# An mLSTM mixer in front of two expert layers: the mixer written as straight code, its output gates requested on ScalarE's queue, two other requests of SP moved by a tile

## The chip, the cores and the metric

One Trainium2 chip, one of its NeuronCores. The metric is the time of one execution on the device in microseconds (us). Engines: TensorE (PE; its weight loads are PEld), VectorE (DVE), ScalarE (ACT), GpSimd (POOL) and SyncE (SP), which here only issues transfers. Each engine runs its own instruction stream in order; semaphores tie the streams together.

## The reference

Three stages in float32. The first is a recurrence with gates over 768 steps, for 4 batches of 8 heads of width 40:

```python
m_new = np.maximum(f_gate[:, :, t] + m, i_gate[:, :, t])
f_stab = np.exp(f_gate[:, :, t] + m - m_new)
i_stab = np.exp(i_gate[:, :, t] - m_new)
C = f_stab * C + i_stab * np.einsum('bhd,bhe->bhde', vt, kt)
n = f_stab * n + i_stab * kt
h_tilde = np.einsum('bhde,bhe->bhd', C, qt)
denom = np.maximum(np.abs((n * qt).sum(-1)), 1.0)
y[:, :, t] = sigmoid(o_gate[:, :, t]) * h_tilde / denom
```

Its output, 3072 tokens of width 320, goes through a routed layer of 8 experts (`w_gate`, `w1`, `w2`; each expert takes 384 tokens in the order of the scores) and then a dense layer with an ELU-like function (`w_in`, `w_out`). The change lies in the first stage alone.

## The kernel before

**Mixer (to about 165 us).** The recurrence is computed in tiles of 128 steps with all 8 heads: 6 tiles (`NCH`) for each of 4 batches (`B`), so 24 (`G`), numbered g = 6 b + c. Buffers of a tile are kept three times (`RING` = 3, u = g % 3). For a tile TensorE makes the products of exponents (`exponents`, L724), transposes `k` and `q` (`gather_in`, L695 and L700), and works on the tile before it: the part carried by the state (`carried`, L769), the state's addend from weighted keys and values (`addend`, L751), the products with the values (`products`, L782); then the output of two tiles before is transposed (`rows_to_columns`, L789), and the scores `k` times `q` are made (`scores`, L735). In every third tile (u = 2) it also makes the router's logits of three tiles (`gate_three`, L809) and turns them (`gate_turned`, L814), which needs ScalarE's copy `by_expert`.

ScalarE per tile: tanh of the output gates (`out_gate`, L624, reads `o_in`), copies `kT` and `qT`, the two exponentials `W` (L654), in a tile with u = 2 the upper part of a weight piece (`split_hi`, L1048) and `by_expert` (L661), then the copy `xT` (L639). GpSimd weights the keys, masks `W`, scales the state and makes the lower part of a weight piece. VectorE multiplies scores by `W`, sums and divides, and from the second batch on also runs, in tiles c = 2 to 4, a piece of the routing for the batch before (`choose_start`, `choose_keys`, `first_compare`).

**The loop.** The first batch is written out; batches 1 to 3 run in a hardware loop (`eng.Fori(1, B)` in `tiles`, L192) on every engine. Waits inside it compare with registers.

**Transfers.** SP issues nearly all of them, in the order of its program, and an issue can only start when the one before it is through. A tile's inputs `k`, `q`, `o_gate` and `v` are 128 x 8 x 40 floats each (160 KB in runs of 160 bytes). SP works in slots, one for each tile g, and in slot g it asks for what tile g + 3 needs: `turn` waits until GpSimd and TensorE have used tile g's `k` and `q` and ScalarE its output gates, and loads `k`, `q` and `o_in`; in two of six slots four small loads of exponents' rows follow (`load_exponents`, L268 and L269, from `part_rows` in DRAM: a half of a batch, three tiles); `finished` stores tile g - 2's output; `next_values` loads the values of tile g + 2. Slots with g % 3 = 2 end with a piece of `w_in` (`weights`, four loads, L1033 and L1036), which waits until GpSimd is through with the piece before. Piece i is used by ScalarE in tile 3 i + 2, all in one staging buffer.

Of the kernel before, what the change touches and what calls it, by code (L numbers as in the profile page):

```python
# [24 lines left out]
def build(nc, q, k, v, i_gate, f_gate, o_gate, w_gate, w1, w2, w_in, w_out, out):  # L25
# [17 lines left out]
    with ExitStack() as ctx, ExitStack() as mixer:  # L43
# [160 lines left out]
        def before_it(b, c, n):  # L204

            return None if peeled(b) and b * NCH + c < n else (b, c - n)

# [8 lines left out]

        def peeled(g):
            return isinstance(g, int)

        FIRST_STEPS, HALF_STEPS = 3, 10  # L220
# [4 lines left out]
        def own_half(b, c):  # L225

            return peeled(b) and b == 0 and c == RING

        def three_beside(g, u):
            return u == RING - 1 and not (peeled(g) and g < RING)  # L230

# [13 lines left out]
        def _(sp):  # L245
# [42 lines left out]
            def weights(i):  # L288

                if not (peeled(i) and i < 1):  # L290
# [16 lines left out]
            def finished(gp, u):  # L307
                sp.wait_ge(y_ok, gp + 1)
                store(gp, u)

            def next_values(gp, b, c, u):
                sp.wait_ge(h_pe, gp + 1)
                load_values(b, c, u)

            for j in range(NCH - RING):
                turn(j, (0, j), 0, RING + j, j % RING)
                if j == 0:
# [3 lines left out]
                if j > 1:  # L321
                    finished(j - 2, j - 2)
                if j > 0:
                    next_values(j - 1, 0, RING + j - 1, j - 1)
                if j == RING - 1:
                    weights(1)
            with sp.Fori(1, B) as b:
                for c in range(NCH):
                    g = b * NCH + c - RING
                    turn(g, before_it(b, c, RING), b, c, c % RING)  # L330
                    if c in (0, RING - 1):
                        sp.wait_ge(e_pe, g * 2 + 2)
                        sp.sem_inc(sync_turn_mixer)
# [5 lines left out]
            next_values(G - RING - 1, B - 1, NCH - 1, (NCH - 1) % RING)  # L339
            for j in range(G - RING - 2, G):  # L340
                finished(j, j % RING)
            for u in range(RING):
# [3 lines left out]
        def _(pool):  # L346
# [36 lines left out]
            def body(b, c):  # L383
# [25 lines left out]
                if peeled(b) and c == 2:  # L409
                    tables.early_by_gpsimd()  # L410
# [5 lines left out]
        def _(dve):  # L416
# [74 lines left out]
            def finish(b, c):  # L491

                g, u, i = tile_of(b, c)
                dve.wait_ge(fin_step, g * 6 + 2)
                nq = num[:, :, :, D:V1].rearrange("p n r o -> p (n r o)")
                nc.vector.tensor_scalar(den[:], nq, -2.0, 2.0, ALU.mult, ALU.max).then_inc(fin_step, 1)

                dve.wait_ge(th_ok, g + 1)
                nc.vector.scalar_tensor_tensor(out=yn[:], in0=o_th[u][:], scalar=1.0, in1=num[:, :, :, 0:D].rearrange("p n r d -> p (n r) d"),
                                               op0=ALU.add, op1=ALU.mult).then_inc(fin_step, 1)  # L500
                dve.wait_ge(fin_step, g * 6 + 3)
                nc.vector.scalar_tensor_tensor(out=den[:], in0=nq, scalar=2.0, in1=den[:],
                                               op0=ALU.mult, op1=ALU.max).then_inc(fin_step, 1)
# [3 lines left out]
                if not (peeled(g) and g < RING):  # L507
# [29 lines left out]
            def body(b, c):  # L537
# [15 lines left out]
                if last:  # L553
                    finish(*last)
                if peeled(b) and b == 0 and c == 0:
                    low_parts(1)
                if peeled(b):
                    if c == 4:
# [25 lines left out]
        def _(act):  # L584
# [35 lines left out]
            def out_gate(g, u, i):  # L620
                act.wait_ge(out_gates_in[u], (i + 1) * 16)
                if not (peeled(g) and g < RING):
# [18 lines left out]
            def body(b, c):  # L641
                g, u, i = tile_of(b, c)
                if not (peeled(g) and g < 2):
                    out_gate(g, u, i)
# [3 lines left out]
                nc.scalar.copy(qT[u][:], pTQ).then_inc(qt_ok, 1)  # L648
                if peeled(g) and g == 1:
# [12 lines left out]
                if not (peeled(g) and g < 2):  # L662
                    transposed(g - 2, (u - 2) % RING)
                if peeled(b) and b == 0 and c == 1:
                    by_token(1)
# [6 lines left out]
        def _(pe):  # L672
# [14 lines left out]
            def gather_in(b, c):  # L687
# [8 lines left out]
                ins.then_inc(kt_pe, 1)  # L696
                if not (peeled(g) and g < 3):
                    pe.wait_ge(xt_ok, g - 2)
# [14 lines left out]
            def exponents(b, c):  # L713
# [3 lines left out]
                if c % RING == 0:  # L717
                    pe.wait_ge(exp_in[half], b * EXPONENTS + (EXPONENTS if half else FIRST_EXPONENTS))
                if peeled(g) and g < 1:
                    pe.wait_ge(columns_in, 32)  # L720
                for par, rows in enumerate(HALVES):
                    if not (peeled(g) and g < 1):
                        pe.wait_ge(w_ok, g * 2 - 1 + par)
# [3 lines left out]
            def scores(g, u):  # L727
                pe.wait_ge(qt_ok, g + 1)
                pe.wait_ge(kt_ok, g + 1)
                if not (peeled(g) and g < 1):  # L730
                    pe.wait_ge(p_ok, g * 2)
# [23 lines left out]
            def carried(b, c):  # L755
# [3 lines left out]
                g, u, i = tile_of(b, c)  # L759
                if not (peeled(g) and g < 1):  # L760
                    pe.wait_ge(fin_step, g * 6 - 4)
                if peeled(g) and g == 1:
                    pe.wait_ge(cols_step, 6)
# [8 lines left out]
            def products(b, c):  # L772

                g, u, i = tile_of(b, c)
                if not (peeled(g) and g < 1):
                    pe.wait_ge(fin_step, g * 6 - 4)
# [23 lines left out]
            def gate_three(b, c):  # L800

                g, u, i = tile_of(b, c)
                pe.wait_ge(xt_ok, g - RING + 1)
                if peeled(g) and g < 2 * RING:
                    pe.wait_ge(wg_in, 48)
# [10 lines left out]
            def body(b, c):  # L816
                g, u, i = tile_of(b, c)
                exponents(b, c)
                if not (peeled(g) and g < 1):
                    gather_in(b, c)  # L820
                last = before_it(b, c, 1)
                if last:
                    carried(*last)
                    if peeled(b) and b == 0 and c == 1:
                        warm(2)
                    addend(*last)
                if peeled(b) and b == 0 and c == 1:
                    warm(1)
# [4 lines left out]
                if three_beside(g, u):  # L833
                    gate_three(b, c)
                if not (peeled(g) and g < 2):
                    pe.wait_ge(qt_ok, g + 1)
# [1379 lines left out]
```

## Time and profile before

| what | us |
|---|---|
| median of 3 runs | 807.01 |
| lowest and highest run | 806.97 and 811.36 |
| the profiled execution's own time | 808.14 |
| its span in the trace | 806.4 |

Over the span TensorE is busy 95%, VectorE 65%, ScalarE 58%, GpSimd 49%. That share covers a mixer of 165 us and expert layers of 640 us with different limits. A row of a timeline is: start, duration, engine, line, operation, output and inputs, count, and in brackets the idle time of the engine ahead of it and what ended that. Rows of SP have a q behind the engine's name, and their duration is that of issuing. "PEclk" is TensorE's granted clock as a share of 2.4 GHz; 0.50 is its lower level, 1.2 GHz.

### The profile page before, as it was taken

To read this page: it belongs to the slowest core of one execution; us is meant where nothing else is said; L and a number is where in the kernel's file an instruction comes from. 1 tells how busy PE (TensorE), PEld (TensorE's weight loads), DVE (VectorE), ACT (ScalarE), POOL (GpSimd) and SP (SyncE) were. 2 spreads that over 40 slices of the span, in tenths; PEclk is the share of its full clock that TensorE was granted. 3 is DMA by queue.
4 is the path that set the end of the run, shared out by engine and by line. 5 is a ranking of instruction groups with operands and counts; after the bars stand their busy time and mean duration, and the time that the engine had idled before them with its cause. 6 is when DMAs were issued, how large, how long until landed. Compare 5 with 4: busy or idle time off the path is not lost.

```text
span 806.4 us, 19219 instructions
## 1 busy us (share of the span) xinstructions
PE 768.1 (95%) x6783; PEld 704.4 (87%) x6783; DVE 524.4 (65%) x1437; ACT 470.3 (58%) x1003; POOL 392.9 (49%) x468
## 2 busy tenths in 40 slices
PE   9978889899899999999999999999999999999995
PEld 8867778778689988999899999999998999999894
DVE  8867587868778758666864776486668656452441
ACT  7545556322338835872776288458727762893663
POOL 7545465544406841662456165517624661674243
PEclk9999999999999999999999999999999999999998
DMA  8979899634211221212021112112120212221000
GB/s 131 164 134 165 148 167 173 126 108 133 82 47 48 75 63 33 80 50 71 27 79 48 56 54 67 60 37 78 51 71 26 79 42 63 62 60 41 1 1 24
DMA packets 137766, 61.01 MB, mean 76 GB/s; under 512 B 104472, under 2 KB 135960, under 8 KB 137688
## 3 DMA queue, kind: packets, MB, share of 16 engines
q1 hardware_dynamic: 135208, 52.10, 29.8%
q0 software_dynamic: 2464, 7.89, 3.0%
q8 instruction: 45, 0.74, 0.4%
q14 instruction: 33, 0.27, 0.1%
q10 hardware_dynamic: 16, 0.01, 0.0%
HBM read 51.67 MB, written 8.26 MB: 74 GB/s over the span
## 4 chain that ended last, share of the span: by engine, by line
PE 64%; ACT 6%; DVE 4%; issue 2%; POOL 1%; DMA 1%; ACTq 0%; SPq 0%; POOLq 0%
PE bank L1971 7%; PE bank L2066 7%; PE bank L1972 7%; PE bank L1978 6%; PE bank L2068 6%; PE bank L2067 6%; PE bank L1980 3%; PE bank L1979 3%; PE bank L2024 3%; PE bank L2026 3%; PE bank L2025 3%; PE bank L1904 2%; PE bank L2012 2%; PE bank L2009 1%; ACT unit L1824 1%
## 5 line engine op out<-in xcount | busy, mean ns | idle before, releaser
L1363 POOL TENSOR_TENSOR gl_lo<-unit,gl_hi 128x384 fp32r<-128x384 f32 x128 | 130.4, 1019 | 267.0 <-ACT gl_hi L1840 266.8
L2066 PE MATMUL bank<-Wo_hi,gl_hi 128*128 128x320 f32 x384 | 124.8, 325 | 0.6 <-POOL gl_lo L1363 0.6
L2068 PE MATMUL bank<-Wo_hi,gl_lo 128*128 128x320 f32 x384 | 118.6, 309 | 0.0
L2067 PE MATMUL bank<-Wo_lo,gl_hi 128*128 128x320 f32 x384 | 118.3, 308 | 0.0
L1804 ACT ACTIVATE hid_hi<-bank 128x384 fp32r<-128x384 f32 x64 | 31.4, 491 | 130.7 <-PE bank L1980 130.7
L1638 DVE SCALAR_TENSOR_TENSOR unit<-bank,unit 128x384 f32<-128x384 f32 x104 | 57.8, 556 | 73.7 <-ACT bank L1833 73.7
L1821 ACT ACTIVATE unit<-bank 128x384 f32<-128x384 f32 x128 | 62.3, 487 | 48.4 <-PE bank L1980 39.3
L1971 PE MATMUL bank<-x_hi,Wi_hi 128*128 128x384 f32 x224 | 80.2, 358 | 2.4 <-DVE unit L1641 1.6
L1972 PE MATMUL bank<-x_hi,Wi_lo 128*128 128x384 f32 x224 | 75.8, 338 | 0.0
L2066 PEld LDWEIGHTS bank<-Wo_hi,gl_hi 128*128 128x128 f32 x384 | 72.5, 189 | 3.1 <-POOL gl_lo L1363 3.1
L1641 DVE TENSOR_TENSOR unit<-unit,bank 128x384 f32<-128x384 f32 x128 | 70.9, 554 | 4.4
L2067 PEld LDWEIGHTS bank<-Wo_lo,gl_hi 128*128 128x128 f32 x384 | 72.3, 188 | 0.0
L2068 PEld LDWEIGHTS bank<-Wo_hi,gl_lo 128*128 128x128 f32 x384 | 72.1, 188 | 0.0
L1621 DVE SCALAR_TENSOR_TENSOR hid_lo<-bank,hid_hi 128x384 fp32r<-128x384 f32 x64 | 35.4, 553 | 54.5 <-ACT hid_hi L1804 54.3
L1824 ACT ACTIVATE unit<-unit 128x384 f32<-128x384 f32 x128 | 67.3, 526 | 4.1
L1840 ACT CAST gl_hi<-unit 128x384 fp32r<-128x384 f32 x128 | 63.9, 499 | 3.9 <-DVE unit L1641 3.6
L398 POOL TENSOR_SCALAR_AFFINE_SELECT W<-W 128x512 f32<-128x512 f32 x48 | 33.2, 714 | 51.7 <-ACT W L654 51.7
L1978 PE MATMUL bank<-x_lo,Wi_hi 128*128 128x384 f32 x224 | 57.4, 337 | 0.0
L1833 ACT ACTIVATE bank<-unit 128x384 f32<-128x384 f32 x104 | 51.5, 495 | 3.0
L1070 POOL TENSOR_TENSOR W_split<-stage,W_split 128x512 fp32r<-128x512 f32 x32 | 41.7, 1304 | 10.0 <-ACT W_split L1050 9.9
L1971 PEld LDWEIGHTS bank<-x_hi,Wi_hi 128*128 128x128 f32 x224 | 42.1, 188 | 3.6 <-DVE unit L1641 3.6
L1971 PE MATMUL bank<-x_hi,W_hi 128*128 128x384 f32 x128 | 44.1, 344 | 0.2 <-ACT x_hi L1793 0.2
(303 smaller groups left out, 2053.2 us busy)
## 6 DMA issues: line engine op xcount, KB each, us to landing
stage<-in_moe_w_dram SPq DMA_DIRECT2D x32, 320.0 KB, 2.9
stage<-in_moe_w_dram SPq DMA_DIRECT2D x32, 256.0 KB, 2.6
stage<-in_moe_w_dram SPq DMA_DIRECT2D x96, 64.0 KB, 2.5
k_in<-in_k_dram SPq DMA_DIRECT2D x24, 160.0 KB, 3.6
q_in<-in_q_dram SPq DMA_DIRECT2D x24, 160.0 KB, 4.4
o_in<-in_o_gate_dram SPq DMA_DIRECT2D x24, 160.0 KB, 4.1
v_in<-in_v_dram SPq DMA_DIRECT2D x24, 160.0 KB, 3.6
x_rows<-xt SPq DMA_DIRECT2D x24, 160.0 KB, 3.4
```

The source lines that it names most:

```text
L1363: nc.gpsimd.tensor_tensor(gl_lo[:, b, :], ex[:, b, :], gl_hi[:, b, :].bitcast(F32), ALU.subtract).then_inc(gl_ok, 1)
L1638: nc.vector.scalar_tensor_tensor(out=ex[:, b, :], in0=exp_at(f), scalar=1.0, in1=th[:, f % 2, :], op0=ALU.add, op1=ALU.mult).then_inc(em_o ...
L1641: nc.vector.tensor_tensor(ex[:, b, :], ex[:, b, :], ring[(NF + f) % 3][:, 0:CAP], ALU.max).then_inc(g_ok, 1)
L1821: nc.scalar.activation(ex[:, b, :], ring[(NF + f) % 3][:, 0:CAP], ACT.Relu, scale=-1.0).then_inc(neg_ok, 1)
L1824: nc.scalar.activation(th[:, f % 2, :], ex[:, b, :], ACT.Tanh, scale=-0.5).then_inc(th_ok, 1)
L1840: nc.scalar.copy(gl_hi[:, b, :], ex[:, b, :]).then_inc(gl_hi_ok, 1)
L1971: nc.tensor.matmul(to, w_hi[:, c, cols], x_hi[m][:, c, :], start=(c == 0), stop=False)
L1972: nc.tensor.matmul(to, w_lo[:, c, cols], x_hi[m][:, c, :], start=False, stop=False)
L1978: nc.tensor.matmul(to, w_hi[:, c, cols], x_lo[m][:, c, :], start=False, stop=False)
L2066: nc.tensor.matmul(acc[j][:, 0:DM], gl_hi[:, f % RG, t_], Wo_hi[:, f, :], start=(f == 0), stop=False)
L2067: nc.tensor.matmul(acc[j][:, 0:DM], gl_hi[:, f % RG, t_], Wo_lo[:, f, :], start=False, stop=False)
L2068: return nc.tensor.matmul(acc[j][:, 0:DM], gl_lo[:, f % RG, t_], Wo_hi[:, f, :], start=False, stop=(f == NF2 - 1))
```

## The change

Four edits, all in the mixer.

1. `tiles` runs all four batches as written-out code; `peeled` and all registers go. Buffers, arithmetic and the order on TensorE, VectorE and GpSimd stay.
2. The output gates of tiles 3 to 23 are requested by ScalarE (`next_out_gates`), behind tile g's two exponentials, for tile g + 3. SP's slots lose that load and the wait for `th_ok`. The first three tiles' gates stay on SP.
3. The rows of exponents of a later half are requested in slots with g % 3 = 2 (`next_exponents`), as soon as tile g's products of exponents are done. Before, a first half was asked for in the slot after that, a second half in the same slot as now.
4. A piece of `w_in` is requested at the end of slots with g % 3 = 0, a slot later.

```diff
         def tiles(eng, body):
 
-            for c in range(NCH):
-                body(0, c)
-            with eng.Fori(1, B) as b:
+            for b in range(B):
                 for c in range(NCH):
                     body(b, c)
...
-            def turn(gp, tile, b, c, u):
-
-                sp.wait_ge(kw_ok, states_through(*tile))
-                sp.sem_inc(sync_turn_mixer)
-                sp.wait_ge(qt_pe, gp + 1)
-                sp.wait_ge(th_ok, gp + 1)
-                load(b, c, u)
+            def next_rows(g):
+
+                sp.wait_ge(kw_ok, states_through(*divmod(g, NCH)))
+                sp.wait_ge(qt_pe, g + 1)
+                load_rows(*divmod(g + RING, NCH), g % RING)
+
+            def next_exponents(g):
+
+                span = g // RING + 2
+                sp.wait_ge(e_pe, g * 2 + 2)
+                load_exponents(span // 2, span % 2)
...
-            with sp.Fori(1, B) as b:
-                for c in range(NCH):
-                    g = b * NCH + c - RING
-                    turn(g, before_it(b, c, RING), b, c, c % RING)
-                    if c in (0, RING - 1):
-                        sp.wait_ge(e_pe, g * 2 + 2)
-                        sp.sem_inc(sync_turn_mixer)
-                        load_exponents(b, 0 if c == 0 else 1)
-                    finished(g - 2, (c - 2) % RING)
-                    next_values(g - 1, *((b, c - 1) if c else (b - 1, NCH - 1)), (c - 1) % RING)
-                    if c % RING == RING - 1:
-                        weights(b * 2 + c // RING)
...
+            for g in range(G):
+                if g + RING < G:
+                    next_rows(g)
+                if g == 0:
                     sp.wait_ge(exp_const, 4)
                     sp.wait_ge(parts_out, 16)
                     load_exponents(0, 1)
+                elif g % RING == RING - 1 and g // RING + 2 < G // RING:
+                    next_exponents(g)
+                if g > 1:
+                    finished(g - 2)
+                if 0 < g <= G - RING:
+                    next_values(g - 1)
+                if g % RING == 0 and g > 0:
+                    weights(g // RING)
...
+            def next_out_gates(g, u):
+                if g + RING < G:
+                    b, c = divmod(g + RING, NCH)
+                    act.wait_ge(th_ok, g + 1)
+                    act.dma_start(o_in[u][:, :, :], o_gate[b, :, c * P:(c + 1) * P, :].rearrange("h t d -> t h d")).then_inc(out_gates_in[u], 16)
...
                 for par in range(2):
                     act.wait_ge(e_pe, g * 2 + par + 1)
                     nc.scalar.activation(W[u][:, par], pE[par], ACT.Exp).then_inc(w_ok, 1)
+                next_out_gates(g, u)
                 if u == RING - 1:
```

On SP, the slot that asks for the rows of exponents of a batch's first half. Before, first pass of the loop, c = 0 (slot 3): names end in the buffer's number, ISA and REGISTER_ALU rows compute addresses and waits.

```order
L252 DMA k_in0<-in_k_dram 128x8x40
L252 DMA q_in0<-in_q_dram 128x8x40
L255 DMA o_in0<-in_o_gate_dram 128x8x40
L332 ISA
L268 ISA
L268 DMA exp_l0<-part_rows 8x1x384
L269 REGISTER_ALU
L269 DMA exp_r0<-part_rows 2x4x384
L268 ISA
L268 DMA exp_l0<-part_rows 8x1x384
L269 ISA
L269 DMA exp_r0<-part_rows 2x4x384
```

Now, slots 2 and 3:

```order
L247 DMA k_in2<-in_k_dram 128x8x40
L247 DMA q_in2<-in_q_dram 128x8x40
L263 DMA exp_l0<-part_rows 8x1x384
L264 DMA exp_r0<-part_rows 2x4x384
L263 DMA exp_l0<-part_rows 8x1x384
L264 DMA exp_r0<-part_rows 2x4x384
L267 DMA x_rows<-xt0 128x320
L257 DMA v_in1<-in_v_dram 128x8x40
L247 DMA k_in0<-in_k_dram 128x8x40
L247 DMA q_in0<-in_q_dram 128x8x40
L267 DMA x_rows<-xt1 128x320
L257 DMA v_in2<-in_v_dram 128x8x40
```

The four loads into `exp_l0` and `exp_r0` stand behind slot 2's `k` and `q`, ahead of the store, the values and the `k` and `q` of slot 3; no `o_in` stands in SP's stream.

On SP, a weight piece. Before, loop, c = 2 and the start of c = 3 (slots 5 and 6):

```order
L262 DMA v_in1<-in_v_dram 128x8x40
L291 REGISTER_ALU
L1033 ISA
L1033 DMA stage0<-in_moe2_w_in_dram 128x2x256
L1036 ISA
L1036 DMA stage0<-in_moe2_w_in_dram 64x256 x3
L301 REGISTER_ALU
L303 REGISTER_ALU
L252 ISA
L252 DMA k_in0<-in_k_dram 128x8x40
L252 DMA q_in0<-in_q_dram 128x8x40
L255 DMA o_in0<-in_o_gate_dram 128x8x40
```

Now, the end of slot 5, slot 6 and the start of slot 7:

```order
L267 DMA x_rows<-xt0 128x320
L257 DMA v_in1<-in_v_dram 128x8x40
L247 DMA k_in0<-in_k_dram 128x8x40
L247 DMA q_in0<-in_q_dram 128x8x40
L267 DMA x_rows<-xt1 128x320
L257 DMA v_in2<-in_v_dram 128x8x40
L1028 DMA stage0<-in_moe2_w_in_dram 128x2x256
L1031 DMA stage0<-in_moe2_w_in_dram 64x256 x3
L247 DMA k_in1<-in_k_dram 128x8x40
L247 DMA q_in1<-in_q_dram 128x8x40
```

The piece (`stage0`) stood between slot 5's values and slot 6's `k`; it now stands behind slot 6's values.

On ScalarE, a tile with u = 2 that has a weight piece. Before, loop, c = 2:

```order
L654 ACTIVATE W2<-bank2 128x512
L653 REGISTER_ALU
L654 ACTIVATE W2<-bank3 128x512
L657 ISA
L1048 ISA
L1048 COPY Wi_hi<-stage0 128x2x256
L1049 ISA
L1049 ACTIVATE Wi_hi<-stage0,half_sign 128x256
L661 COPY by_expert<-bank7 96x128
L639 COPY xT0<-bank0 128x384
```

Now, the same tile, g = 8:

```order
L648 ACTIVATE W2<-bank2 128x512
L648 ACTIVATE W2<-bank3 128x512
L618 DMA o_in2<-in_o_gate_dram 128x8x40
L1043 CAST Wi_hi<-stage0 128x2x256
L1044 ACTIVATE Wi_hi<-stage0,half_sign 128x256
L656 COPY by_expert<-bank7 96x128
L633 COPY xT0<-bank0 128x384
```

One row is new: the request of `o_in2` for tile 11, between the second exponential and the split of the weight piece.

## Rows read from the trace of the kernel before

**Rows 1.** Windows: busy time and count by engine, PEclk, DMA share, GB/s.

```profile
core 0: us, PE busy (x) PEld busy (x) DVE busy (x) ACT busy (x) POOL busy (x), PEclk, DMA share, GB/s
42.49:81.44 38.95, 32.23 (x566) 26.86 (x565) 27.34 (x77) 20.03 (x43) 19.44 (x26) 1.00 0.87 152
81.44:120.92 39.48, 34.16 (x565) 28.41 (x564) 27.49 (x77) 19.99 (x43) 20.47 (x27) 0.93 0.96 158
120.92:155.45 34.53, 32.11 (x565) 27.29 (x565) 27.31 (x77) 20.12 (x43) 19.10 (x25) 0.98 0.99 170
100.00:110.00 10.00, 9.09 (x142) 7.47 (x141) 7.28 (x23) 5.73 (x14) 6.21 (x8) 1.00 1.33 190
```

**Rows 2.** Waits of TensorE, 18 to 157 us: total, times, longest.

```profile
PE bank L809 <- DVE num L479: 5.5, 4, 1.9
PE bank L724 <- DMA exp_r<-part_rows: 4.9, 3, 2.3
PE bank L751 <- DMA v_in<-in_v_dram: 3.7, 4, 1.7
PE bank L814 <- ACT by_expert L661: 1.2, 2, 0.7
PE bank L751 <- ACT kT L646: 0.5, 2, 0.2
```

**Rows 3.** Timeline of TensorE at tiles 6 and 12 and at L809.

```profile
44.93 0.51 PE L724 MATMUL bank<-exp_r,exp_l 64*128 64x512 f32 x2 [1.28 <-DMA exp_r<-part_rows]
...
48.12 0.55 PE L789 MATMUL bank<-ident,xt 128*128 128x128 f32 x3
...
79.95 0.86 PE L809 MATMUL bank<-xT,wg 128*32 128x128 f32 x18 [1.39 <-DVE num L479]
...
84.86 0.79 PE L724 MATMUL bank<-exp_r,exp_l 64*128 64x512 f32 x2 [2.26 <-DMA exp_r<-part_rows]
...
89.47 0.55 PE L789 MATMUL bank<-ident,xt 128*128 128x128 f32 x3
...
118.58 1.36 PE L809 MATMUL bank<-xT,wg 128*32 128x128 f32 x18 [1.89 <-DVE num L479]
...
153.97 0.86 PE L809 MATMUL bank<-xT,wg 128*32 128x128 f32 x18 [1.88 <-DVE num L479]
```

**Rows 4.** Timeline of SP: duration is that of issuing.

```profile
40.17 0.72 SPq L268 DMA_DIRECT2D exp_l<-part_rows  x1
...
42.96 0.27 SPq L269 DMA_DIRECT2D exp_r<-part_rows  x1
...
48.04 1.88 SPq L262 DMA_DIRECT2D v_in<-in_v_dram  x1
...
77.60 0.38 SPq L252 DMA_DIRECT2D k_in<-in_k_dram  x1
...
106.11 0.39 SPq L252 DMA_DIRECT2D k_in<-in_k_dram  x1
...
107.85 0.53 SPq L255 DMA_DIRECT2D o_in<-in_o_gate_dram  x1
...
108.58 0.98 SPq L272 DMA_DIRECT2D x_rows<-xt  x1
...
110.37 0.51 SPq L1033 DMA_DIRECT2D stage<-in_moe_w_in_dram  x1
...
113.80 0.38 SPq L252 DMA_DIRECT2D k_in<-in_k_dram  x1
```

**Rows 5.** Line L255, requests of output gates: ns shortest, median, longest.

```profile
L255 SPq DMA_DIRECT2D o_in<-in_o_gate_dram x24: 534/692/1757, 2.8 to 143.1; - x24
```

**Rows 6.** Timeline of ScalarE: ordinary tiles and tiles with a weight piece.

```profile
61.41 0.62 ACT L1048 CAST Wi_hi<-stage 128x512 f32 x1 [2.57 <-DMA stage<-in_moe_w_in_dram]
...
133.85 1.11 ACT L654 ACTIVATE W<-bank 128x512 f32<-128x512 f32 x2
...
136.34 0.26 ACT L661 COPY by_expert<-bank 96x128 f32<-96x128 f32 x1 [0.37 <-PE bank L809]
...
142.37 0.48 ACT L639 COPY xT<-bank 128x384 f32<-128x384 f32 x1 [1.38 <-PE bank L789]
```

More of the change, by code:

```diff
@@ L204, in before_it @@
         def before_it(b, c, n):
-            return None if peeled(b) and b * NCH + c < n else (b, c - n)
+            return None if b * NCH + c < n else divmod(b * NCH + c - n, NCH)
         def states_through(b, c):
@@ L215, in kept_through @@
             return b * (NCH - 2) + c // NCH * (NCH - 2) + min(c % NCH, NCH - 2)
-        def peeled(g):
-            return isinstance(g, int)
         FIRST_STEPS, HALF_STEPS = 3, 10
@@ L225, in own_half @@
         def own_half(b, c):
-            return peeled(b) and b == 0 and c == RING
+            return b == 0 and c == RING
         def three_beside(g, u):
-            return u == RING - 1 and not (peeled(g) and g < RING)
+            return u == RING - 1 and g >= RING
         def first_columns(eng, j, done):
@@ L288, in weights @@
             def weights(i):
-                if not (peeled(i) and i < 1):
+                if i > 0:
                     sp.wait_ge(pieces.ok, i)
-                    sp.sem_inc(sync_turn_mixer)
                 pieces.fetch_up(sp, 0, lambda r, c: w_in[r, c], i)
@@ L408, in body @@
                     pieces.split_lo(True, i, 0, W_in).then_inc(pieces.ok, 1)
-                if peeled(b) and c == 2:
+                if b == 0 and c == 2:
                     tables.early_by_gpsimd()
@@ L506, in finish @@
                 dve.wait_ge(fin_step, g * 6 + 6)
-                if not (peeled(g) and g < RING):
+                if g >= RING:
                     dve.wait_ge(x_stored[u], i * 16)
@@ L554, in body @@
                     finish(*last)
-                if peeled(b) and b == 0 and c == 0:
+                if b == 0 and c == 0:
                     low_parts(1)
-                if peeled(b):
+                if b == 0:
                     if c == 4:
@@ L642, in body @@
                 g, u, i = tile_of(b, c)
-                if not (peeled(g) and g < 2):
+                if g >= 2:
                     out_gate(g, u, i)
@@ L648, in body @@
                 nc.scalar.copy(qT[u][:], pTQ).then_inc(qt_ok, 1)
-                if peeled(g) and g == 1:
+                if g == 1:
                     high_parts(1)
@@ L661, in body @@
                     nc.scalar.copy(by_expert[0:RING * SLOT, :], pG[0:RING * SLOT, :]).then_inc(three_ok, 1)
-                if not (peeled(g) and g < 2):
+                if g >= 2:
                     transposed(g - 2, (u - 2) % RING)
-                if peeled(b) and b == 0 and c == 1:
+                if b == 0 and c == 1:
                     by_token(1)
@@ L696, in gather_in @@
                 ins.then_inc(kt_pe, 1)
-                if not (peeled(g) and g < 3):
+                if g >= 3:
                     pe.wait_ge(xt_ok, g - 2)
@@ L718, in exponents @@
                     pe.wait_ge(exp_in[half], b * EXPONENTS + (EXPONENTS if half else FIRST_EXPONENTS))
-                if peeled(g) and g < 1:
+                if g < 1:
                     pe.wait_ge(columns_in, 32)
                 for par, rows in enumerate(HALVES):
-                    if not (peeled(g) and g < 1):
+                    if g >= 1:
                         pe.wait_ge(w_ok, g * 2 - 1 + par)
@@ L729, in scores @@
                 pe.wait_ge(kt_ok, g + 1)
-                if not (peeled(g) and g < 1):
+                if g >= 1:
                     pe.wait_ge(p_ok, g * 2)
@@ L759, in carried @@
                 g, u, i = tile_of(b, c)
-                if not (peeled(g) and g < 1):
+                if g >= 1:
                     pe.wait_ge(fin_step, g * 6 - 4)
-                if peeled(g) and g == 1:
+                if g == 1:
                     pe.wait_ge(cols_step, 6)
@@ L774, in products @@
                 g, u, i = tile_of(b, c)
-                if not (peeled(g) and g < 1):
+                if g >= 1:
                     pe.wait_ge(fin_step, g * 6 - 4)
@@ L803, in gate_three @@
                 pe.wait_ge(xt_ok, g - RING + 1)
-                if peeled(g) and g < 2 * RING:
+                if g < 2 * RING:
                     pe.wait_ge(wg_in, 48)
@@ L818, in body @@
                 exponents(b, c)
-                if not (peeled(g) and g < 1):
+                if g >= 1:
                     gather_in(b, c)
@@ L823, in body @@
                     carried(*last)
-                    if peeled(b) and b == 0 and c == 1:
+                    if b == 0 and c == 1:
                         warm(2)
                     addend(*last)
-                if peeled(b) and b == 0 and c == 1:
+                if b == 0 and c == 1:
                     warm(1)
@@ L834, in body @@
                     gate_three(b, c)
-                if not (peeled(g) and g < 2):
+                if g >= 2:
                     pe.wait_ge(qt_ok, g + 1)
```

29 lines of the change are left out of this document (9 added, 20 removed).

## The prediction

> **What bounds the kernel now.** I looked first at the mixer in batches, then at what its slowest engine waits for, then at who is late.
>
> The windows cut the mixer at the score products (L735) of the last tile of each batch: 38.95, 39.48 and 34.53 us for the three batches that run in the hardware loop [rows 1]. TensorE is busy 32 to 34 us in each, VectorE 27, ScalarE 20, GpSimd 19 to 20. The same work takes 4 to 5 us longer in the first two windows, so these hold waits, not work.
>
> Which waits: TensorE's own list between 18 and 157 us names five [rows 2]. One, 5.5 us, is VectorE's `num` in the last tile of a batch. The other four, 10.3 us, go back to transfers: exponent rows (4.9), values (3.7), `by_expert` (1.2, behind a late weight piece on ScalarE, as at 61.41 us with 2.57 us of waiting [rows 6]) and `kT` (0.5, behind late output gates).
>
> Why are they late? SP's own rows answer it [rows 4]. One tile costs SP 4.26 us of issuing: from `k` at 106.11 to the weight piece at 110.37, with the output gates at 107.85. From tile 12's `k` at 77.60 to tile 18's at 113.80 SP needs 36.2 us, about the batch's own length. The exponents of tile 6 are issued from 40.17 on, the last of the four until 42.96 + 0.27 = 43.23, and still have to land. TensorE is through with tile 5 at 44.93 - 1.28 = 43.65 and starts tile 6 at 44.93 [rows 3]. SP's issuing is the slowest thing in the loop; TensorE waits because SP asks late.
>
> Are the transfers themselves the limit? With queues full, between 100 and 110 us, 190 GB/s move. A batch moves 152 GB/s x 38.95 us = 5.9 MB [rows 1], so at 190 GB/s it needs 31.2 us. That is under 34.5.
>
> **The change part by part.**
>
> *Output gates to ScalarE's queue* (21 of 24 requests; the first three stay on SP). SP loses per tile the stretch from 107.85 to the next row at 108.58, 0.73 us. Six tiles: 36.2 - 4.4 = 31.8 us per batch, under the 34.53 that TensorE and VectorE need. From then on SP no longer sets the pace. On ScalarE a request stands behind the pair of exponentials W and ahead of xT (in a weight tile: ahead of the split). The trace has o_in requests on SP alone: 0.534 / 0.692 / 1.757 us, shortest, median, longest [rows 5]. What covers one: the pair takes 1.11 us [rows 6], half of it (0.55) after the second is handed over, and behind it ScalarE idles 1.38 us in an ordinary tile, 0.37 in a weight tile [rows 6]. So a request of 0.69 us costs nothing in either kind (cover 0.92 and 1.93). One of 1.757 costs 0.84 us in each of the 6 weight tiles that have both a request and a `by_expert`: 5.0 us. A gain from this placing by itself I exclude, since the gates were waited for by ScalarE, which TensorE saw only as `kT` and counted above. I take 0, nearest to the median; the range keeps 5.0.
>
> The Trainium skill speaks against a gain here. "DMA: Bandwidth & Descriptors", section "Issuing engines are not separate DMA queues", says that requests from several engines run on the same 16 DMA engines and that a second issuer saves only sequencer time, usually little. By that rule alone the forecast would be no change, 807. The row says that sequencer time is what is short (36.2 us of issuing per batch), so I side with the row; the rule's case stands below as a rival.
>
> *Exponents a tile sooner.* The first half's rows are requested behind tile g % 3 = 2 instead of g % 3 = 0, ahead of the next tile's `k` and `q`. They no longer stand behind a weight piece, the next `k`, `q` and the output gates; the same holds for tile 12. The waits of 1.28 and 2.26 us [rows 3] go: 3.54. The third wait in that line (4.9 - 3.54 = 1.4 us, tile 3) stays: those rows follow `part_rows`, whose landing the change doesn't touch. If one output-gate load more in front of it delays it, at 1,024 rows of 160 bytes (160 KB at 190 GB/s: 0.9 us), that is +0.9; if SP gets there sooner, up to -1.4.
>
> *Weight pieces a tile later.* A piece asked for in slot 3i is used by ScalarE in tile 3i+2. SP's slot 3i can start behind q's transposes of that tile, so about two tiles of 34.53 / 6 = 5.8 us remain for the four issues of a piece and its landing. With SP on time I price it at nothing. If SP stayed a tile behind, the two `by_expert` waits (1.2 us, the longest 0.7 [rows 2]) could come in all six such tiles: +4.2 at 0.7 each.
>
> *Straight code.* It takes away register instructions and two taken branches. On TensorE, VectorE and ScalarE I count nothing: their rows stand back to back. On SP it can only help, and SP then has slack. Nothing is subtracted.
>
> **The sum**, against the profiled execution's own 808.14 us (span 806.4, 1.7 around it):
> - exponents -3.54, values -3.7, `by_expert` -1.2, `kT` -0.5
> - clock: after the 2.26 us wait the granted clock falls and tile 12 runs from 84.86 to 89.47, 4.61 us, where tile 6 took 44.93 to 48.12, 3.19 [rows 3]: -1.42
> - given back: VectorE's wait at the end of batch 1 is 1.39 us, in the other two 1.89 and 1.88 [rows 3]; without the late transfers batch 1 gets the larger: +0.49
> - ScalarE's requests, weight pieces, straight code: 0
>
> Together -9.87, so 798.3. Cross-check from above: if the first two windows shrink to the third's 34.53, 4.42 + 4.95 = 9.37 is saved, 798.8. I take the middle, -9.6, so 798.5 for such an execution; the profiled one is 1.13 over the median of the runs (807.01), so 797.4.
>
> What then bounds a batch is TensorE with VectorE: the third window shows their pace with hardly a wait on a transfer, and its 1.88 us wait on `num` stays, as the lookup work on VectorE is unchanged. That wait can again pull the clock down: it did at 118.58 (1.89 us; the products after it take 1.36 instead of 0.86) and didn't at 153.97 (1.88 us) [rows 3]. One such fall is in the sum, as before; one more or less is about 1.5 us.
>
> **The rivals.**
> - *A: the late requests were only half of it*; ScalarE's cost (up to 5.0) or late weight pieces (up to 4.2) eat part. Gain 3 to 7, 800 to 804. For it: ScalarE is tight in weight tiles (0.37 us). Against: median request 0.69. Chance 0.22.
> - *B: the DMA engines are the bound.* If the 158 GB/s of the second window were all they give, 5.9 MB need 37.5 us and nothing is won: 807. For it: their busy share is 0.96 and 0.99 in two windows. Against: 170 GB/s over the whole third window and 190 over 10 us; at 170 a batch needs 34.8, which still gives -9. Chance 0.12. (The Trainium skill's sentence on issuing engines, above, points this way.)
> - *C, slower: the requests hold ScalarE.* If one takes t us there, the loss is 6 x (t - 0.92) + 15 x (t - 1.93); it equals 9.6 us at t = 2.1, and at 2.5 the kernel loses 9 net, 816. For it: two issuers at once have back-pressure, and SP's `v` once took 1.88 [rows 4]. Against: 2.5 is 1.4 times the longest of 24 o_in requests, and it would have to be usual. Chance 0.06.
>
> **How the numbers follow.** Forecast 0.60, A 0.22, B 0.12, C 0.06. The forecast's own range is 794 to 800: down by a fall of the clock fewer and the 1.4 us at tile 3, up by a fall more. A's reach to 804 and a part of B's small gains must be taken in to leave 2 in 10 out: 793.5 to 804. One per cent of 807, about what a measurement of this kernel can tell from no change, is 8.1 us: faster by more means under 798.9. About five sixths of the forecast's 0.60 and little of the rest lie there: 0.52. Slower by over 1% is most of C, 0.06. The remaining 0.42 is within 1%.
>
> **What the changed profile would show.** Right: the three batch windows near 34 us each, no TensorE wait on `exp_r` but tile 3's, none on `v_in`, none or one on `by_expert`, about 5.5 to 6 us on `num`; SP waiting on engines; o_in issued on ScalarE in under 0.9 us; the DMA rate about 175 GB/s in the batches. Wrong: requests over 1.5 us on ScalarE with TensorE waiting for xT or `by_expert` (A, C), or `v_in` and `exp_r` still late though asked for in time (B). A gain with windows still unequal would mean that SP wasn't the cause.

## The result and the profile after

| what | before | after |
|---|---|---|
| median, us | 807.65 (8 runs) | 802.69 (8 runs) |
| lowest and highest run | 806.11 and 811.36 | 799.73 and 803.82 |
| the profiled execution | 808.14 | 799.73 |

The measured ratio is 0.9928, 95% interval 0.9910 to 0.9947; the medians differ by 5.0 us. That is inside the range and within 1%, but 5.3 us short of the value predicted. The execution that was profiled is the lowest of the eight. The same kernel profiled again (below, `again`) took 802.34, so I read both traces: the first for what the change can reach, the second for what it usually reaches.

The windows of the changed kernel, cut at the same products (L730 now), columns as in [rows 1]:

```profile
45.57:79.69 34.12, 31.43 (x566) 26.70 (x565) 27.32 (x77) 19.87 (x43) 21.08 (x28) 1.00 1.03 186
79.69:114.45 34.76, 32.64 (x565) 27.95 (x564) 27.03 (x77) 19.83 (x43) 18.64 (x25) 0.95 0.94 171
114.45:147.81 33.36, 31.24 (x565) 26.71 (x565) 27.04 (x77) 19.84 (x43) 19.43 (x26) 1.00 0.70 140
```

The batches last 34.12, 34.76 and 33.36 us against 38.95, 39.48 and 34.53: 10.72 us less. But the first window begins at 45.57, not at 42.49: the first batch lost 3.08 us. From the last scores to the end of the span, 650.2 us follow where 651.0 did. So 10.72 - 3.08 + 0.8 = 8.4 us, the difference of the two profiled executions (808.14 - 799.73).

TensorE's waits between 18 and 157 us, as in [rows 2]:

```profile
PE bank L804 <- DVE num L467: 5.3, 4, 2.0
PE bank L719 <- DMA exp_r<-part_rows: 2.8, 1, 2.8
PE bank L746 <- ACT kT L640: 1.0, 3, 0.3
PE bank L690 <- DVE C L513: 0.9, 3, 0.3
```

Values and `by_expert` are gone from the list, the exponents of tiles 6 and 12 too; what is left of that line is tile 3's wait, twice as long as the 1.4 us it was. `num` is as before. The requests that moved, on ScalarE (nanoseconds shortest, median, longest; first and last start in us), the engine that SP now waits for most, and the row in which most of that waiting ends:

```profile
L618 ACTq DMA_DIRECT2D o_in<-in_o_gate_dram x21: 374/375/444, 12.7 to 126.2; - x21
```

```profile
SPq L267 <- DVE xt L498: 20.0, 7, 7.2
```

```profile
139.14 15.69 SPq L267 DMA_DIRECT2D x_rows<-xt  x4
```

A request on ScalarE's queue takes 0.375 us, about half of what it took on SP (0.692, [rows 5]). SP waits 20 us for VectorE, in order to store outputs, but 16.2 of them come after 139 us, ahead of the last four stores, when no tile's inputs are left to ask for. In the batches SP has hardly become idle: from tile 6's `k` at 33.78 to tile 12's at 65.83 its 40 requests take 29.5 of the 32.05 us. What has changed is that TensorE no longer waits for what SP asks for.

### The profile page after: what moved, and what is told of

Its sections match the earlier page's. It is cut to its first block, busy times and chain, and to the rows that moved or that the text cites. A ratio compares the mean times of both kernels' runs of the same rounds, so it can differ in the third digit from the quotient of the medians.

```text
span 798.0 us, 18419 instructions
## 1 busy us (share of the span) xinstructions
PE 765.9 (96%) x6783; PEld 703.6 (88%) x6783; DVE 522.8 (66%) x1437; ACT 470.1 (59%) x1003; POOL 393.2 (49%) x468
## 4 chain that ended last, share of the span: by engine, by line
PE 65%; ACT 6%; DVE 4%; issue 2%; POOL 1%; DMA 1%; ACTq 0%; SPq 0%; POOLq 0%
PE bank L1966 7%; PE bank L2061 7%; PE bank L1967 7%; PE bank L1973 7%; PE bank L2063 6%; PE bank L2062 6%; PE bank L1975 3%; PE bank L1974 3%; PE bank L2019 3%; PE bank L2021 3%; PE bank L2020 3%; PE bank L1899 2%; PE bank L2007 2%; PE bank L2004 1%; ACT unit L1819 1%
## 5 line engine op out<-in xcount | busy, mean ns | idle before, releaser
L386 POOL TENSOR_SCALAR_AFFINE_SELECT W<-W 128x512 f32<-128x512 f32 x48 | 33.8, 728 | 47.5 <-ACT W L648 47.5
```

## The experiments

Eleven runs in three sets; each set ran beside the kernel before on the same chip, with medians 807.98, 808.03 and 807.74. The ratios to before are given as measured; the quotients of the medians differ from them by up to 0.0013, so a difference of two medians is good to about 1 us. Diffs are against the changed kernel. "SP's gaps" are the times between the end of one of SP's requests and the start of the next, summed from the request of one `k` to that of the `k` six tiles on.

### Which part gains: `again`, `straight`, `gates_only`

`again` is the changed kernel unchanged. 

> The changed kernel once more, for a second profile of it. If the gain sits in the mixer's three later batches and the loss in its start, the second profile shows batches (from one last tile's score products to the next) of 33.4 to 35 us against 38.95, 39.48 and 34.53 before, and a wait of 2 to 3 us on the exponents of tile 3 against 1.40 before. Time 800 to 803.5; if the falls of TensorE's clock make the spread between executions, the batches differ from the first profile's by about 1.5 us for each fall more or less.

`straight` keeps the written-out loop alone; the other three edits are undone:

```diff
-                load_rows(*divmod(g + RING, NCH), g % RING)
+                sp.wait_ge(th_ok, g + 1)
+                load(*divmod(g + RING, NCH), g % RING)
...
-                elif g % RING == RING - 1 and g // RING + 2 < G // RING:
-                    next_exponents(g)
+                elif g % NCH == RING and g + RING < G:
+                    sp.wait_ge(e_pe, g * 2 + 2)
+                    load_exponents((g + RING) // NCH, 0)
+                elif g % NCH == NCH - 1 and g < G - 1:
+                    sp.wait_ge(e_pe, g * 2 + 2)
+                    load_exponents((g + 1) // NCH, 1)
...
-                if g % RING == 0 and g > 0:
-                    weights(g // RING)
+                if g % RING == RING - 1 and g + RING < G:
+                    weights((g + 1) // RING)
...
-                next_out_gates(g, u)
```

> Straight code alone: SP's order, the output gates on SP, exponents and weight pieces all as before. If SP's issuing sets the pace (my theory), only the gaps that register instructions left between two issues go (0.05 to 0.1 us each, some 40 issues a batch): batches of 36 to 38 us, tile 3's wait as before at 1.4 us, late values and exponents still there, 803 to 806. If branches and registers were the cost on the other engines too (rival), batches fall to about 34 us and it takes 797 to 800.

`gates_only` undoes the exponents' and the weights' edits as above and leaves the gates on ScalarE. 

> Straight code and the output gates on ScalarE; exponents and weight pieces where they were before. If SP's issuing time was the cost (theory), this alone brings nearly the whole gain: batches of 34 to 35.5 us, no wait on values, 801 to 804, with tile 3's wait still near 2.8 us. If asking for the exponents earlier was what paid (rival), the waits on them at tiles 6 and 12 stay at 1.3 and 2.3 us and the batches stay at 36 to 38, 804 to 806.

| kernel | median | ratio to before, 95% | the three batches, us | SP's gaps, tiles 6 to 12 and 12 to 18 |
|---|---|---|---|---|
| before | 807.98 | 1 | 38.95, 39.48, 34.53 | 10.45, 9.81 |
| straight | 803.99 | 0.9955 (0.9939 to 0.9970) | 33.84, 34.73, 35.90 | 2.81, 2.40 |
| gates_only | 800.01 | 0.9911 (0.9893 to 0.9929) | 33.82, 33.33, 33.33 | 2.53, 2.08 |
| again | 802.85 | 0.9941 (0.9925 to 0.9957) | 35.59, 33.39, 33.54 | |

Two things that I had not predicted. Written-out code alone, priced at nothing, gains 4.0 us: it takes some 7.5 us out of SP's gaps in every batch of 46 requests. Its time is as expected, but its batches are shorter than the 36 to 38 us, tile 3's wait is 1.8 us instead of 1.4, and the waits on the exponents of tiles 6 and 12 are gone. And the gates on ScalarE bring another 4.0 on top, after which all batches run at 33.3 to 33.8 us, a little more than expected; the remaining two edits then lose 2.8 us (800.01 to 802.85; the intervals overlap by 0.0004). No run has the gates on ScalarE with the loop kept, so the two halves hold for this order alone: what the gates would gain without straight code isn't shown.

The Trainium skill, "DMA: Bandwidth & Descriptors", section "Issuing engines are not separate DMA queues", says that issuing from another engine saves only sequencer time, usually little beside the transfer. The traces agree that it saves issuing time: between the `k` of tiles 6 and 12 SP's requests take 32.69 us in `straight` (46) and 29.98 in `gates_only` (40), so the ones that stay don't get shorter. Little it isn't here: the same transfers, with 21 of the requests on the other queue, cost 4.0 us less, since TensorE waited for what SP asked for late.

### Is it SP's gaps that straight code takes away: `sp_gaps`

`straight` with three semaphore increments ahead of each of a slot's loads and stores, on SP alone; all other engines keep their written-out code:

```diff
+            def pause():
+                for _ in slots:
+                    sp.sem_inc(sync_turn_mixer)
...
+            slots += [1, 2, 3]
```

> The straight run with three semaphore increments ahead of each of SP's requests from tile 3 on (weight pieces: ahead of the first of their four loads), which puts back on SP, and on SP alone, about the gaps that the loop's register instructions left there: 0.07 us each, so 0.2 us a request, some 8 us a batch. If straight code pays through SP's gaps (theory), batches of 37 to 40 us come back with late exponents and values, 806 to 808.5. If it pays through the other engines (rival), it stays near the straight run, 803 to 805.

SP's rows for the inputs of tile 16, of `straight`:

```profile
96.32 0.61 SPq L247 DMA_DIRECT2D k_in<-in_k_dram  x1
96.97 0.95 SPq L247 DMA_DIRECT2D q_in<-in_q_dram  x1
97.96 0.63 SPq L250 DMA_DIRECT2D o_in<-in_o_gate_dram  x1
98.64 0.90 SPq L267 DMA_DIRECT2D x_rows<-xt  x1
```

and of `sp_gaps`:

```profile
101.98 0.40 SPq L254 DMA_DIRECT2D k_in<-in_k_dram  x1
102.60 0.70 SPq L254 DMA_DIRECT2D q_in<-in_q_dram  x1
103.53 0.45 SPq L258 DMA_DIRECT2D o_in<-in_o_gate_dram  x1
104.21 0.75 SPq L279 DMA_DIRECT2D x_rows<-xt  x1
```

In the first the next request starts 0.04 to 0.05 us after the one before has ended (96.32 + 0.61 = 96.93, then 96.97), in the second 0.22 to 0.23; before it was 0.20 at one place (107.85 + 0.53, then 108.58, [rows 4]) and 0.21 on average (9.81 us over 46 requests). The gaps of six tiles are 10.34 and 10.33 us, those of the loop. The median is 806.77 (0.9981, 0.9966 to 0.9996), and in the profiled execution, the longest of the thirteen (810.61), TensorE waits again as it did:

```profile
PE bank L764 <- DMA v_in<-in_v_dram: 5.7, 7, 1.3
PE bank L822 <- DVE num L486: 4.1, 4, 1.5
PE bank L737 <- DMA exp_r<-part_rows: 3.9, 3, 1.9
PE bank L827 <- ACT by_expert L674: 3.5, 3, 2.8
```

With the gaps back on SP, 2.8 of the 4.0 us are lost again (2.1 of 3.6 by the ratios, whose intervals overlap by 0.0004) and late values and exponents return, though every other engine runs straight code. So more than half of what straight code gains is SP's gaps. The rest, 1.2 us or so, I can't place; the loops of TensorE, VectorE or ScalarE may have a part in it.

### What loses: `weights_soon`, `exps_late`, `gates_on_sp`

Each undoes one edit. `weights_soon` asks for the weight pieces in the slot of before:

```diff
-                if g % RING == 0 and g > 0:
-                    weights(g // RING)
+                if g % RING == RING - 1 and g + RING < G:
+                    weights((g + 1) // RING)
```

> The changed kernel with the weight pieces asked for where they were before (end of slots with g % 3 = 2); gates on ScalarE and the exponents a tile sooner stay. If the later piece is what the changed kernel loses against gates_only (802.8 against 800.0; theory), piece 1 lands at about 39 us instead of 44.1, by_expert is never waited for, and it takes 799 to 801. If the earlier exponents are the loss (rival), it stays at 802 to 803.5 with batches over 34 us.

`exps_late` undoes the exponents' edit, `gates_on_sp` that of the gates (both as in `straight`). 

> The changed kernel with the exponents of a first half asked for where they were before; gates on ScalarE and the weight pieces a tile later stay. The complement of the run before it: if the later piece is the loss (theory) it stays near the changed kernel, 801.5 to 803.5, with by_expert waited for at tile 5 or 8; if the earlier exponents are (rival), 799.5 to 801.

> The changed kernel with all output gates on SP again, in its slots, so straight code with exponents a tile sooner and weight pieces a tile later. The straight run had batches of 33.8, 34.7 and 35.9 us with SP issuing 33 to 34 us in 36. If SP's time is still short there (theory), the two moved requests gain nothing and the piece a tile later comes later still: 804 to 807, by_expert waited for. If the earlier exponents are worth something by themselves (rival): 801 to 803.

| kernel | median | ratio, 95% | TensorE waits for `by_expert` |
|---|---|---|---|
| again | 802.85 | 0.9941 (0.9925 to 0.9957) | 1.8 us, 2 times |
| weights_soon | 799.18 | 0.9895 (0.9873 to 0.9917) | none |
| exps_late | 802.11 | 0.9924 (0.9903 to 0.9946) | 2.0 us, once |
| gates_on_sp | 805.82 | 0.9973 (0.9957 to 0.9990) | 7.0 us, 3 times |

The later weight pieces are what costs: without them the kernel gains 3.7 us more, with intervals that don't touch. In `again` the piece of slot 6 can be followed. SP's rows:

```profile
50.77 0.78 SPq L247 DMA_DIRECT2D k_in<-in_k_dram  x1
51.60 2.30 SPq L247 DMA_DIRECT2D q_in<-in_q_dram  x1
53.94 0.71 SPq L267 DMA_DIRECT2D x_rows<-xt  x1
54.70 0.43 SPq L257 DMA_DIRECT2D v_in<-in_v_dram  x1
55.17 0.77 SPq L1028 DMA_DIRECT2D stage<-in_moe_w_in_dram  x1
55.99 2.91 SPq L1031 DMA_DIRECT2D stage<-in_moe_w_in_dram  x3
```

ScalarE, and TensorE behind it:

```profile
62.21 0.62 ACT L1043 CAST Wi_hi<-stage 128x512 fp32r<-128x512 f32 x1 [2.23 <-DMA stage<-in_moe_w_in_dram]
```

```profile
63.44 0.33 PE L809 MATMUL bank<-ident,by_expert 128*128 128x128 f32 x1 [1.67 <-ACT by_expert L656]
```

And in `weights_soon` the same split, with no wait:

```profile
58.75 0.64 ACT L1043 CAST Wi_hi<-stage 128x512 fp32r<-128x512 f32 x1
```

The piece's issues end at 58.90 and it lands at 62.2; ScalarE could have had it from about 60.0 on. One slot earlier it lands at 57.3. Tiles 6 and 7 have no routing work on VectorE and last 4.55 and 4.76 us, and `q` took 2.30 us to issue there, so the two tiles that the piece has are the shortest of the batch. In the other trace of the changed kernel the same piece lands at 59.6, so that ScalarE waits 0.64 us and TensorE doesn't. The trace of `again` shows 1.8 us of the loss (35.59 against 33.8 in the batch). That of `exps_late`, its longest execution (805.54), shows that a late piece can cost more:

```profile
PE bank L813 <- ACT by_expert L660: 2.0, 1, 2.0
```

```profile
47.95:84.50 36.55, 33.93 (x565) 29.07 (x564) 27.40 (x77) 19.45 (x42) 20.89 (x28) 0.92 1.00 176
```

The wait of 2.0 us comes in tile 5, which takes 8.74 us where it takes 6.49 in `weights_soon`, and from 47 to 54 us the granted clock is at 0.50, so tile 6 takes 7.28 instead of 4.55. How often that happens, and so what makes up the 2.8 to 3.7 of the medians, the profiles don't say.

`gates_on_sp` has the same late piece with a busier SP: ScalarE waits for the staging buffer 11.6 us in four tiles, the longest 3.8, and the kernel gains 2.2 us. That is no more than `straight` does with neither re-ordering (4.0, the intervals overlap): without the relief that the gates' move gives SP, the two re-ordered requests win nothing that can be measured. The exponents' edit by itself changes nothing that can be measured, with either place of the pieces: 802.85 with it and 802.11 without (`again`, `exps_late`), 799.18 with it and 800.01 without (`weights_soon`, `gates_only`).

### The lost start: `start_sp`, `start_soon`, `gates_warm`

Before tile 3 TensorE waits for the first exponents' rows, 2.80 us in the changed kernel:

```profile
28.21 0.79 PE L719 MATMUL bank<-exp_r,exp_l 64*128 64x512 f32 x2 [2.80 <-DMA exp_r<-part_rows]
```

In `again` it is 3.50. The rows ahead, ScalarE's two first requests among SP's:

```profile
14.10 2.21 SPq L257 DMA_DIRECT2D v_in<-in_v_dram  x1
16.35 2.15 SPq L1028 DMA_DIRECT2D stage<-in_moe_w_in_dram  x1
18.54 1.85 SPq L1031 DMA_DIRECT2D stage<-in_moe_w_in_dram  x3
20.43 0.58 SPq L291 DMA_DIRECT2D part_rows<-parts  x1
12.66 0.44 ACTq L618 DMA_DIRECT2D o_in<-in_o_gate_dram  x1
17.17 0.38 ACTq L618 DMA_DIRECT2D o_in<-in_o_gate_dram  x1
```

and SP's of before:

```profile
15.08 1.27 SPq L262 DMA_DIRECT2D v_in<-in_v_dram  x1
16.40 0.88 SPq L1033 DMA_DIRECT2D stage<-in_moe_w_in_dram  x1
17.32 1.84 SPq L1036 DMA_DIRECT2D stage<-in_moe_w_in_dram  x3
19.34 0.46 SPq L297 DMA_DIRECT2D part_rows<-parts  x1
```

With two more transfers ahead in the queues, `v` and the first stage load take 2.21 and 2.15 us to issue instead of 1.27 and 0.88, and `part_rows`, on which all exponents' rows wait, goes out 1.09 us later. Not all of that is the two requests: in `straight`, which has none on ScalarE, one of the two loads takes 2.22 us as well, and `part_rows` goes out at 19.61. `start_sp` asks for these two gates on SP, behind the first exponents:

```diff
+                if g < 2:
+                    sp.wait_ge(th_ok, g + 1)
+                    load_out_gates(0, RING + g, g)
...
-                next_out_gates(g, u)
+                if g > 1:
+                    next_out_gates(g, u)
```

> The changed kernel, but the gates of tiles 3 and 4 are asked for by SP behind the exponents of tile 3, so ScalarE sends nothing before tile 2. If the two early requests (at 12.66 and 17.17 us) are what makes SP late with part_rows (20.43 instead of 19.34) and so tile 3 late (theory), part_rows is issued at about 19.4, tile 3 waits 1.2 to 1.6 us instead of 2.80, the clock doesn't fall there, and it takes 2.5 to 3.5 us less than the changed kernel: 799 to 801. If the start is late for straight code or ScalarE's own time (rival), nothing changes: 802 to 804.

It took 805.12 (0.9968, 0.9956 to 0.9981): slower, a miss. The wait before tile 3 did shrink, to 1.83 us, with `part_rows` out at 19.79. But piece 1, already a tile late and now behind the extra requests, is asked for until 42.54 (40.95 in `again`), and the next wait is larger; the profiled execution is the longest of the six (807.45):

```profile
48.27 0.47 PE L813 MATMUL bank<-ident,by_expert 128*128 128x128 f32 x1 [3.90 <-ACT by_expert L660]
```

`start_soon` is the same edit together with that of `weights_soon`, to take this away. 

> weights_soon with the gates of tiles 3 and 4 asked for by SP behind tile 3's exponents (as in start_sp, but with the weight pieces a tile sooner again). If the two early requests on ScalarE are what makes tile 3 late (theory), its wait is 1.8 us as in start_sp instead of 2.8, and with a piece in time nothing is lost at tile 5: 797.5 to 798.7 against 799.2. If SP's extra loads there cost as much as they save (rival): 799 to 801, with a wait on by_expert or on values at tiles 4 to 6.

It took 798.68 (0.9875, 0.9851 to 0.9899), tile 3's wait 2.02 us. Against `weights_soon` (0.9895) that is no difference that the intervals hold up. That pieces a slot sooner turn 805.12 into 798.68 is once more the price of the late pieces, larger here because the start delays them further.

What the two early requests do to tile 3's wait shows across the traces of the written-out kernels: in the five that have them and no extra products it is 2.78 to 3.50 us (the changed kernel, `again`, `gates_only`, `weights_soon`, `exps_late`), in the five without 1.79 to 2.02 (`straight`, `sp_gaps`, `gates_on_sp`, `start_sp`, `start_soon`). Before it was 1.40; the 0.4 to 0.6 us that is left over isn't explained.

The other half of the lost start is the clock. After the wait of 2.80 us the granted clock (the first number behind the counts in brackets) falls; windows of the changed kernel around tile 3:

```profile
26.00:28.20 2.20, 0.00 (x0) 0.00 (x0) 2.13 (x7) 0.00 (x0) 1.81 (x5) 1.00 0.40 65
28.20:31.60 3.40, 3.39 (x20) 2.63 (x22) 0.81 (x1) 1.25 (x3) 0.47 (x1) 0.50 1.37 173
31.60:34.00 2.40, 2.40 (x63) 2.18 (x62) 1.69 (x4) 0.94 (x3) 1.70 (x3) 0.99 1.52 157
```

TensorE does nothing up to 28.20 and then runs at 0.50, the lower level, 1.2 GHz, for 3.4 us. `gates_warm` is `gates_only` with eight products that nobody reads in that wait:

```diff
+                if g == RING:
+                    pe.wait_ge(w_ok, g * 2)
+                    warm(8, to=2)
```

> gates_only with 8 more dummy products (about 2 us) on TensorE ahead of tile 3's exponents, where it waits 2.8 us and its clock then falls to 0.50 for 3.4 us. If idling there pulls the clock down (theory), the fall goes and tile 3 with the score products behind it (9.68 us in gates_only) takes about 8.2: 1.5 us less than gates_only, 798 to 799. If the fall has another cause (rival), the same 800 and a fall at the same place.

```profile
26.00:28.20 2.20, 1.50 (x14) 1.31 (x12) 2.13 (x7) 0.00 (x0) 1.94 (x5) 1.00 0.24 40
28.20:31.60 3.40, 3.14 (x61) 2.74 (x62) 1.11 (x3) 2.02 (x4) 0.38 (x2) 1.00 1.31 176
```

The clock stays at 1.00 here, where it falls in `gates_only` too (0.71 in the second window); from tile 2's scores to tile 3's it takes 8.22 us instead of 9.68, and the first batch ends at 44.09 instead of 45.44. The median is 798.60 (0.9881, 0.9860 to 0.9902) against 800.01: the size that the trace gives, though the two intervals overlap.

### The pieces together: `best`

`weights_soon` with the eight products before tile 3, and five before the router's products of the later batches' last tiles, in the wait for `num`:

```diff
+                    if c == NCH - 1 and b > 0:
+                        pe.wait_ge(w_ok, g * 2 + 2)
+                        warm(5, to=2)
```

> weights_soon with 8 dummy products ahead of tile 3's exponents and 5 ahead of the router's products in the last tile of batches 1 to 3, where TensorE waits 1.5 to 2 us for VectorE. If idling pulls the clock down at both places (theory), there is no fall at 28 to 30 us nor between 75 and 150, and it takes 1.4 to 2.5 us less than weights_soon: 796.7 to 797.8. If the falls in the last tiles are rare enough, only the first is won: 797.8; if the dummy products hold up the real ones, 799 or more.

```profile
44.09:77.92 33.83, 32.53 (x576) 27.90 (x575) 27.32 (x77) 19.88 (x43) 20.37 (x28) 1.00 1.05 186
77.92:111.25 33.33, 32.52 (x576) 27.91 (x575) 27.05 (x77) 19.82 (x43) 18.80 (x25) 1.00 1.04 181
111.25:144.60 33.35, 32.54 (x576) 27.90 (x575) 27.06 (x77) 19.82 (x43) 19.41 (x26) 1.00 0.81 154
```

The median is 797.28 (0.9860, 0.9836 to 0.9883; runs 796.25 to 798.06), faster than the kernel before and the changed one. The granted clock holds at 1.00 in all three batches, and the batches are no shorter than in `weights_soon` (33.83, 33.33, 33.34), whose clock had held there by itself. The five products fill a wait without shortening it; what they may do is to prevent a fall such as the one at 79.4 us in the changed kernel's trace (0.95 in its second window), which comes in some executions only.

## Why the prediction was right or wrong

**Where the value fell.** The forecast was -9.6 us and the medians give -5.0. The range holds 802.69 only because rival A's reach to 804 was taken into it; the forecast's own 794 to 800 does not. Rival A had the size and one of its causes, the late weight pieces, but not the other one at work, the later start, which costs 3.08 and 4.09 us in the two traces and of which only 0.9 us at tile 3 had been thought of.

**The bound: right.** SP's issuing made TensorE wait. With the requests early the waits on values and on the exponents of tiles 6 and 12 vanished.

**Exponents, values, `kT`, clock in the batches: right in sum.** 9.6 us were predicted for the three batches together; they gained 10.72 and, in `again`, 10.44. That the sum meets them is in part luck: with the pieces in time the three batches gain 12.46 (`weights_soon`: 33.83, 33.33 and 33.34), all of them under the 34.53 that I took for TensorE's and VectorE's pace, and a loss priced at nothing takes some of it back. What I credited to single edits doesn't hold either: undoing the exponents' edit alone costs nothing that can be measured; with the gates on ScalarE, SP asks for those rows in time from either slot. `num` came as predicted, 5.3 us against 5.5, and `kT` grew from 0.5 to 1.0 instead of going.

**Output gates on ScalarE at 0 of its time: right.** 0.375 us per request, under the cover of 0.92. Rival C was far off (its own sum, 9 us net at 2.5, should be 8.4), and so was B: the first window moves 186 GB/s, `gates_only` 188, where B had 158 as the limit.

**"Straight code: nothing is subtracted": wrong.** It gains 4.0 us alone. I had counted 36.2 us of SP's time per batch and called it issuing; 9.8 of them were gaps between requests, and written-out code took 7.4 of these away. So the sum gave the gates the whole gain, of which they bring half in the order measured; whether they would have brought it all without straight code no run shows. Nor did SP get the slack that I gave it: its requests still fill 29.5 of 32.05 us.

**Weight pieces a tile later, at nothing: wrong, by 2.8 to 3.7 us.** The step took two mean tiles of 5.8 us. Ahead of the piece that `again` waits for longest the two tiles last 4.55 and 4.76, and the piece's own time there is slower than I assumed: from 51.60, the start of the `q` that held it up, to the landing at 62.2 it is 10.6 us. The bound of +4.2 held the loss, and so did rival A, which named late pieces as what eats part of the gain; its other cause, ScalarE's time, was none.

**Tile 3's wait: wrong in size.** 1.4 us, between 0.9 more and 1.4 less, was the term. It became 2.8 to 3.5, and a fall of the clock followed: the first batch ends 3.08 us later, 4.09 in `again`. I had counted one gate load more in front of `part_rows`; two came, and SP's next requests took longer, which I had not counted. `straight` had no request on ScalarE and waited 1.8 us, with a fall as well, so a fall doesn't need the 2.8; yet `sp_gaps` and `gates_on_sp` waited 1.88 and 1.99 there and kept 1.00. How the written-out kernels without the two requests came to 1.8 and more from 1.4 I have not followed.

For the trace of `again` the parts add up: 10.44 in the batches, less 4.09 at the start, less 0.5 in the stages behind, is 5.8 us, which is 808.14 - 802.34.

## What to carry to other kernels

Where a queue's issuing sets the pace, split its time into requests and gaps before pricing an edit: gaps of 0.2 us between 46 requests were a quarter of it, and written-out code removed most of them. A load that is moved later must be priced with the length of just those tiles that it has left and with the longest request ahead of it, not with a mean tile and a median. After each relief ask what the earlier requests run into at the start, where here one small transfer, `part_rows`, held up a whole tile. And a wait of the issuing engine proves slack only where it falls: here it came when there was nothing left to ask for.

## What the hardware showed that I had not expected

- A request of the same load takes 0.374 to 0.444 us on ScalarE's queue (changed kernel) and 0.534 to 1.757 on SP's (before), and ScalarE's sequencer hands it over while the engine still works on earlier rows: in the trace of the changed kernel one goes out at 57.35, and the two exponentials that stand before it in the program run from 57.86 on.
- With the gaps gone SP's requests themselves get longer: 46 of them take 32.69 and 34.04 us in `straight`, 30.06 and 26.39 before, 28.44 and 26.70 with the gaps put back. So 2.6 and 7.7 of the 7.6 and 7.4 us that the gaps lost came back as longer requests; in the second stretch SP took no less time than before (36.44 us against 36.20).
- A wait of 1.40 us before tile 3 left the granted clock at 1.00, and eight products of 2.05 us in the wait kept it. Waits of 2.78 to 3.50 us at the same place were followed by 0.50 for 3.4 us in all five traces that have them. Around 2 us the length of the wait doesn't decide: after 1.79, 1.83 and 2.02 us the clock fell, after 1.88 and 1.99 (`sp_gaps`, `gates_on_sp`) it stayed at 1.00.
